# Order of ScalarE and GpSimd between two expert stages: tile copies ahead of a weight split, gathers ahead of its low parts

**Profile.** How to read it: one execution, slowest core, us unless ns; L and a number is a source line. 1 busy time by engine, 2 the same in 40 slices (tenths; PEclk the granted TensorE clock), 3 DMA queues, 4 the chain that set the end, 5 groups by cost and what they waited for, 6 DMA issues and landing times.

```text
span 937.8 us, 16758 instructions
## 1 busy us (share of the span) xinstructions
PE 845.2 (90%) x4655; PEld 707.8 (75%) x4656; DVE 535.7 (57%) x978; ACT 374.5 (40%) x630; POOL 568.9 (61%) x383
## 2 busy tenths in 40 slices
PE   4899999999993699999999999999946699999994
PEld 4688888888882588788887787888734488888883
DVE  5888888888875444454454455445326444455541
ACT  2878878887773311411111111111444023443110
POOL 7675665757603888944444444444880787998474
PEclk9999999999997799999999999999977699999998
DMA  7634445263796566744434333434672665676422
GB/s 164 175 106 107 114 121 144 59 162 104 319 386 225 187 239 245 239 151 160 134 117 140 124 134 134 135 129 143 198 259 100 147 212 193 229 237 207 132 95 108
DMA packets 78210, 157.36 MB, mean 168 GB/s; under 512 B 27876, under 2 KB 28644, under 8 KB 75494
## 3 DMA queue, kind: packets, MB, share of 16 engines
q1 hardware_dynamic: 44742, 67.86, 23.6%
q10 hardware_dynamic: 26624, 67.12, 21.5%
q0 software_dynamic: 6816, 22.04, 7.0%
HBM read 107.66 MB, written 49.33 MB: 167 GB/s over the span
## 4 chain that ended last, share of the span: by engine, by line
PE 75%; POOL 6%; DVE 5%; issue 5%; DMA 4%; ACT 3%; SPq 1%; ACTq 0%; DVEq 0%; POOLq 0%
PE banks L1478 15%; PE banks L1480 15%; PE banks L1479 15%; PE banks L1310 5%; PE banks L1328 4%; PE banks L1329 3%; PE banks L1493 3%; PE banks L1301 3%; PE banks L1302 3%; POOL arena L801 3%; PE banks L1278 3%; DMA tokens_and_shared<-rows_by_slot 2%; PE banks L1467 2%; PE banks L1340 2%; POOL tokens_and_shared L332 2%
## 5 line engine op out<-in xcount | busy, mean ns | idle before, releaser
L801 POOL TENSOR_TENSOR arena<-raw_ring,arena 128x1024 fp32r<-128x1024 f32 x128 | 303.2, 2402 | 191.7 <-ACT arena L996 190.9
L996 ACT ACTIVATE arena<-raw_ring 128x1024 fp32r<-128x1024 f32 x128 | 133.8, 1058 | 416.6 <-PE banks L1480 212.2
L1478 PE MATMUL banks<-arena,split_x 128*128 x352 | 143.0, 406 | 5.3 <-DVE split_x L516 4.4
L1478 PE MATMUL banks<-arena,split_h 128*128 x352 | 142.1, 404 | 6.2 <-DVE split_h L549 3.3
L1480 PE MATMUL banks<-arena,split_x 128*128 x352 | 139.8, 397 | 0.0
L1479 PE MATMUL banks<-arena,split_x 128*128 x352 | 139.6, 396 | 0.0
L1480 PE MATMUL banks<-arena,split_h 128*128 x352 | 137.8, 392 | 0.0
L1479 PE MATMUL banks<-arena,split_h 128*128 x352 | 137.6, 391 | 0.0
L522 DVE TENSOR_SCALAR tokens_and_shared<-banks 128x512 f32<-128x512 f32 x88 | 60.7, 690 | 108.3 <-PE banks L1480 92.8
L1150 DVE TENSOR_TENSOR arena<-banks,arena 128x384 fp32r<-128x384 f32 x192 | 99.1, 543 | 20.4 <-ACT arena L924 20.4
L1144 DVE TENSOR_REDUCE top<-banks 128x1 f32<-128x768 f32 x96 | 91.1, 949 | 19.8 <-PE banks L1302 18.9
(11 more groups left out here) (206 smaller groups left out, 1397.2 us busy)
## 6 DMA issues: line engine op xcount, KB each, us to landing
raw_ring<-in_moe_w ACTq DMA_DIRECT2D x128, 512.0 KB
tokens_and_shared<-rows_by_slot SPq DMA_DIRECT2D x37, 256.0 KB, 3.3
rows_by_slot<-arena SPq DMA_DIRECT2D x8, 1024.0 KB
raw_ring<-in_q SPq DMA_DIRECT2D x40, 192.0 KB, 3.6
raw_ring<-in_k SPq DMA_DIRECT2D x40, 192.0 KB, 4.0
results_by_slot<-tokens_and_shared SPq DMA_DIRECT2D x29, 256.0 KB
rows_by_slot<-arena SPq DMA_DIRECT2D x5, 1028.0 KB
results_by_slot<-arena SPq DMA_DIRECT2D x5, 1024.0 KB
```

Of the source, the lines that this page charges most:

```text
L801: gp.tensor_tensor(arena[:, lo:lo + PIECE], ring[:, slot * PIECE:(slot + 1) * PIECE], arena[:, hi:hi + PIECE].bitcast(F32), ALU.subtract). ...
L996: act.activation(arena[:, hi:hi + PIECE], ring[:, slot * PIECE:(slot + 1) * PIECE], ACT.Copy).then_inc(w_high, 1)
L1478: pe.matmul(out_ap, left[:, 0, tile], hi, start=(b == 0), stop=False)
```

**Old kernel.**

| what | value |
|---|---|
| time before, median of 3 (lowest to highest) | 944.85 us (943.21 to 945.90) |
| span of the profiled execution | 937.8 us |
| PE busy | 845.2 us, 90% |
| GpSimd low part, L801, x128 | mean 2.402 us |
| ScalarE high part, L996, x128 | mean 1.058 us |
| GpSimd time on four late gathers, issue to issue | 1.26 us each, the first at 699.06 us |
| first store of a summed tile by SyncE, right after its wait for stage 0's last store | 691.76 us |
| granted TensorE clock in 680 to 689 us | 1.00 |

**Reference program.**

```python
def reference(**kw):
    attn_out = _attn_ref(q, k, v, centroids)      # [2, 8, 768, 64]
    x = np.ascontiguousarray(attn_out.transpose(0, 2, 1, 3)).reshape(1536, 512)
    x = _moe_ref(x, ...)       # stage 0: top 2 of 8, out += gate * (relu(x @ w1[e]) @ w2[e])
    return _moe2_ref(x, ...)   # stage 1: argmax of x @ w_gate, capacity 384,
                               #          out[i] = gate_w[i] * y[expert of i, place of i]
```

**Patch.** Two moves, both in the lists of stage 1. GpSimd issues the last four gathers before, not after, the first four low parts of expert 1. ScalarE copies all turned tiles before, not after, the first four high parts of expert 1; the exponential for the gates (`gate_terms`) now stands after that expert's second high part, where it stood ahead of the sixth.

```diff
@@ GpSimd @@
-                    low_parts(1, 1, 1, 0, PIECES // 2)
                     gp.wait_ge(st[0].all_stored, 1)
                     for t in range(EARLY, NT):
                         need(gp, combined, t - AHEAD + 1)
                         gather_results(gp, 1, t, x_first[:, t % AHEAD, :]).then_inc(gathered_late[t], 16)
+                    low_parts(1, 1, 1, 0, PIECES // 2)
@@ ScalarE @@
-                    high_parts(1, 1, 1, (1, 2), free=let_go(st[0], whole), end=PIECES // 2)
                     def copy_logits(t):
...
-                    high_parts(1, 1, 1, (1, 2), free=let_go(st[0], whole), middle=gate_terms, start=PIECES // 2)
+                    high_parts(1, 1, 1, (1, 2), free=let_go(st[0], whole), end=2)
+                    gate_terms()
+                    high_parts(1, 1, 1, (1, 2), free=let_go(st[0], whole), start=2)
```

**Estimate beforehand.** The prediction took the second stage's router path (turn, copy, subtract, multiply for 12 tiles, then routing) as the bound, with the gathers second; both gave 10 to 11 us. 944.85 less about 10.5 made 934.3 us, range 930.5 to 939.5.

**Outcome.** New time over old: 0.9915, so faster.

The changed kernel took 935.21 us, the median of 5 runs (931.3 to 937.5), against 943.21 us for the kernel before in its 5 runs (941.62 to 945.9). The ratio is 0.9915, with a 95% interval of 0.9892 to 0.9937: 8.0 us less, a gain of 0.85%. The execution whose profile is shown here took 937.5 us and its span is 935.6 us.

The account below looks back on a forecast made before the run.

Parts of the forecast that it names:

- the earlier start: Before the second stage's router products: ScalarE copies tiles from about 687.8 instead of 697.07, some 9.3 us earlier.
- The clock held: Router tiles of the second stage: clock stays at 1.00, 1.5 against 2.3 us per tile, 12 tiles about 18 us.
- the second bound: Late gathers: issued from about 691.6, last landing near 701.5, perhaps 703; last product near 707; gain 10 to 11 us.
- The four displaced low parts: GpSimd after the last copy: 4 x 2.4 us, free after 10.9 us, before indices at 11.8; up to 1 us allowed.
- The feared starving of expert 1: Second stage: slowed low parts or late pieces delay first gathers and starve expert 1; about 948 us, slower's chance 0.04.
- moves as a block: The rest of the second stage shifts earlier unchanged, so about 10.5 us comes off 944.85.
- The chance given to slower: Chance 0.04: expert 1 starves, while late gathers hold the tiles and the clock falls anyway; about 948 us.

Follow-up runs that it names:

- the two repeats: The changed kernel, unaltered, timed twice more on other occasions against the kernel before: ratios 0.9901 and 0.9907.

**Why the prediction was right, and where it was off.**

- **The main cause of the gain is the earlier start of ScalarE's tile copies between the stages.** Before, ScalarE first made four high parts (the rounded halves of a weight split); ahead of the third and the fourth, and again ahead of the first copy, it waited for GpSimd's low parts (the remainders), whose ends let it load the next raw piece. The first copy began 10.1 us after VectorE's last copy of a stage 0 result, and TensorE idled 10.70 us. With the change the copy began 0.5 us after it, in two further profiles 0.5 and 1.0 us. With the changed kernel's tile copies held until the second late gather had landed, 11.9 us after VectorE's last copy, and nothing else altered, the time was 943.72 us, ratio 1.0012 (0.9991 to 1.0033): the whole gain was gone. The other moves (gathers, high parts, low parts, the exponential) were all kept there, so none of them gives a measurable gain without the early copies. The prediction put the earlier start at 9.3 us; over three profiles it was 9.4 us.

- **The gathers' earlier issue alone is no gain; the two halves need each other.** With only the gathers moved, the kernel took 949.39 us, ratio 1.0093, since the low parts behind them kept ScalarE waiting and TensorE idled 17.96 us. ScalarE's half alone can't proceed: the low parts would wait for high parts that come after the last copies, and those for gathers that come after the low parts. This follows from the order of the lists; it was not tried. The prediction didn't say this, and didn't need it for the sum.

- **The clock held, mostly.** The forecast was that without the idle time TensorE's clock stays at its upper level (2.4 GHz) and that the 12 tiles and the last logits take about 20 us instead of 21. In the first profile of the changed kernel the clock was 1.00 throughout and the stretch, from the first copy to VectorE's first routing operation, took 18.9 us against 21.5 before; in a second it fell to 0.50 after a wait for a late gather, and the stretch took 22.0 us; in a third it took 19.4 us. On average that is 1.4 us gained, beside the 9.4 us of the start. The two profiles of the kernel with the scatters moved, which is the same up to here, took 19.1 and 18.9 us: the clock fell in one of five profiles. The Trainium skill, "TensorE: Matmul & The Clock Gate", Part 1, says that the default state is throttled and that activity releases the throttle; the traces agree, at 0.50 behind each long idle time and 1.00 again after some microseconds of matmuls.

- **The late gathers do form the second bound, as forecast.** In the changed kernel's chain of waits the path goes through the last store (2.03 us), the issues and a gather in flight, 6.39 us where the prediction had 5.07 us and a little for the stores beside it. The 5.07 us were those of an earlier gather, none of the four that the change moves. The first of the four went out 3.2 us after VectorE's last stage 0 copy, where the prediction's 691.6 us mean 4.6; the two errors are of opposite sign, and that they nearly offset each other is luck. Both were small against the 10 us at stake.

- **The four displaced low parts fit.** They ran for 9.26 us beside the routing and left GpSimd 1.78 us of idle time of the former 26.21 us. The routing took 12.0 us in two profiles of the changed kernel and 11.8 in the third, against 11.8 before, so no price of the low parts beside it is shown. The feared starving of expert 1 didn't come: in the second stage TensorE waited for a low part once in three profiles, for 0.9 us.

- Together the routing was done 31.4, 34.6 and 32.1 us after the last stage 0 copy, on average 32.7 against 43.3 us: 10.7 us sooner, where 10 to 11 us were forecast.

- **The step that held least is that the rest of the second stage "moves as a block".** The forecast gain was 10.5 us, and the measured one 8.0 us (10.4 and 8.4 us in the two repeats). The time, 935.21 us, came nearer to the forecast of 934.3 than the gain did, partly by luck: the kernel before measured 943.21 us, where the forecast started from 944.85. From the end of the routing to the third group of transposes of hidden tiles in the second stage the kernel before took 40.8 us, the changed one 44.3, 43.2 and 42.4 us, 2.5 us more on average. Together with the 10.7 us won before it, the profiles give 242.7 us on average from VectorE's last stage 0 copy to the end against 250.8, 8.1 us less. The tile after the three prefetched ones can be loaded only when GpSimd's last scatter has landed, and TensorE now waited there for 2.35, 1.41 and 1.17 us, in the first two followed by some microseconds at the lower clock: the transposes of that tile to the third hidden tile took 8.2 us in both, and 6.6 us in the third. Not all of the 2.5 us need be the change's doing, for only one profile of the kernel before stands against three. Two kernels that ended the routing as late as it or later, the one with the gathers alone moved and the one with the copies held, took 42.7 us for this stretch, with waits of 1.6 and 1.3 us but no fall of the clock. Against those the changed kernel took only 0.6 us more on average. In the kernel before, the rows of that tile were there at most 3.1 us after their load was issued, in the others that waited 3.5 to 4.4 us; whether the change has a part in that is not shown. Beyond this point nothing differs: 166.6 to 166.7 us to the end in all eight profiles.

- With the last four low parts moved behind all scatters, the same stretch took 39.5 and 39.1 us and the wait was gone, which shows that the scatters ahead of that load set the wait. In the time that kernel was 1.1 and 1.9 us below the changed one, with overlapping intervals, where the traces would give about 4 us for this stretch. How much of the 2.5 us between forecast and result is this wait, and how much the scatter of a median of five runs, stays open.

- **The chance given to slower didn't come in, but its mechanism did in part**: a late gather let the clock fall in one of three profiles of the changed kernel, where the stretch took 22.0 us instead of 18.9.

**What to carry to other kernels.**

When two engines hand work to each other in program order, look at which item in each list stands ahead of the work that sets the end, and move filler (here the splitting of weights that are needed some 30 us later) into a wait that is long enough to hold it; here 9.3 us of it fitted into 26.2 us. Both lists have to be moved together: one half of such a swap can be slower than none. And before calling the rest a block, look for the next wait that ends just in time before the change; it may end late after it. One profile of either kernel is not enough to put a price on that.

**What the runs showed of the hardware.**

- **The unchanged part of the program varied by as much as the change brought.** The start of VectorE's last stage 0 copy lay between 684.80 and 693.25 us in eight profiles, though no instruction before it bears on the edits but their line numbers, while the last 166.6 to 166.7 us repeated to 0.12 us. TensorE's waits for tile loads in stage 0 differ (2.0 us in two waits in the earliest, 6.9 us in seven in the latest). Two spans should not be compared without a common mark.
- **How long TensorE stays at the lower clock once it works again is not constant.** In the router tiles it was 9.3 us in the kernel before (698.45 to about 707.8, with 44 matmuls in 10 us), and about 4 us in the kernels with the gathers alone moved (706.72 to about 710.5) and with the copies held (705.98 to about 710.2), after longer idle times (17.96 and 12.53 us against 10.70). Why is not shown.
- **A gather of 256 KB was in flight for 5.07 us in one case and 6.39 us in another**, and with the copies held 7.39 us (from its issue at 697.19 to the copy that it released at 704.61). The two longer ones flew beside the stores of summed tiles, the first before them. The Trainium skill, "DMA: Bandwidth & Descriptors", section "Anatomy of one DMA", has about 2.0 us of fixed cost for a DMA issued by GpSimd, and the moving of the data on top. No gather here was alone, so the traces don't show that figure. A plain store of a result by SyncE took 2.03 us.
